# Linear attention on TensorE regrouped into column tiles of 32, with the rounding of the phases on ScalarE

**Profiler page.** One profiled execution on the slowest core, in us unless ns is written; L12 is line 12 of the kernel. 1 busy time (PEld: TensorE's weight loads), 2 busy tenths in 40 slices (PEclk: granted clock), 3 DMA queues, 4 the chain that ended last, 5 costly groups with the idle time before them and its releaser, 6 DMA issues.

```text
span 1127.5 us, 36418 instructions
## 1 busy us (share of the span) xinstructions
PE 1067.2 (95%) x14142; PEld 980.1 (87%) x14142; DVE 811.5 (72%) x1807; ACT 507.4 (45%) x955; POOL 445.2 (39%) x473
## 2 busy tenths in 40 slices
PE   4799999999999928899999999999999999999998
PEld 2588888888887817899999999999999999999998
DVE  6879999999998888856865865865864864874222
ACT  7767777777776333224324324313323323323422
POOL 6556665656566327613303403403403402502501
PEclk9989999999999958999999999999999999999999
DMA  6434334444443153030030030030030030030000
GB/s 134 80 65 87 80 79 90 91 91 91 91 91 79 39 168 133 29 129 6 21 120 12 21 114 18 21 112 21 21 112 21 21 112 21 14 119 21 15 8 22
DMA packets 163610, 73.74 MB, mean 65 GB/s; under 512 B 140016, under 2 KB 158192, under 8 KB 163568
## 3 DMA queue, kind: packets, MB, share of 16 engines
q1 hardware_dynamic: 160496, 63.73, 21.7%
q0 software_dynamic: 3072, 9.44, 2.6%
HBM read 63.71 MB, written 9.44 MB: 65 GB/s over the span
## 4 chain that ended last, share of the span: by engine, by line
PE 89%; DVE 5%; issue 2%; DMA 2%; ACT 1%; SPq 0%; POOL 0%; DVEq 0%; ACTq 0%; POOLq 0%
PE tb L2271 27%; PE acc L1887 7%; PE acc L1889 7%; PE acc L1888 7%; PE ps_t L864 4%; PE ps_u L908 4%; PE ps_s L934 2%; PE ps_s L923 2%; PE tb L1887 2%; PE tb L1889 2%; PE tb L1888 2%; PE ps_y L967 2%; PE ps_y L973 2%; PE ps_r L897 2%; PE ps_s L955 1%
## 5 line engine op out<-in xcount | busy, mean ns | idle before, releaser
L2082 ACT CAST ab_high<-ab 128x384 fp32r<-128x384 f32 x95 | 48.8, 514 | 222.4 <-DVE ab L2167 206.3
L2167 DVE TENSOR_TENSOR ab<-tb,a_sb 128x384 f32<-128x384 f32 x95 | 52.9, 557 | 97.4 <-PE tb L2271 92.0
L1935 POOL TENSOR_TENSOR w_low<-w1s,w_high 128x384 fp32r<-128x384 f32 x64 | 65.7, 1036 | 144.2 <-ACT w_high L2020 144.2
L1860 POOL DMA_INDIRECT xg<-x_rows,tok_next x24 | 25.0, 1040 | 211.9 <-issue 209.2
L2271 PE MATMUL tb<-x_high,wb_high 128*128 128x384 f32 x288 | 99.6, 346 | 0.0
L1887 PE MATMUL acc<-wo_high,ab_high 128*128 128x384 f32 x288 | 98.1, 341 | 0.1
L2271 PE MATMUL tb<-x_high,wa_high 128*128 128x384 f32 x288 | 97.4, 338 | 0.0
L1889 PE MATMUL acc<-wo_high,ab_low 128*128 128x384 f32 x288 | 97.4, 338 | 0.0
L1888 PE MATMUL acc<-wo_low,ab_high 128*128 128x384 f32 x288 | 97.0, 337 | 0.0
L2072 ACT COPY a_sb<-tb 128x384 f32<-128x384 f32 x96 | 46.1, 480 | 112.8 <-PE tb L2271 112.8
L2271 PE MATMUL tb<-x_high,wb_low 128*128 128x384 f32 x288 | 96.6, 335 | 0.0
(11 more groups left out here) (382 smaller groups left out, 3025.1 us busy)
## 6 DMA issues: line engine op xcount, KB each, us to landing
w1s<-in_moe_w SPq DMA_DIRECT2D x8, 1536.0 KB
w2s<-in_moe_w SPq DMA_DIRECT2D x8, 1152.0 KB, 9.4
a_re_in<-in_a_re SPq DMA_DIRECT2D x30, 192.0 KB, 3.2
a_im_in<-in_a_im SPq DMA_DIRECT2D x30, 192.0 KB, 3.7
qk<-in_q SPq DMA_DIRECT2D x24, 192.0 KB, 2.8
qk<-in_k SPq DMA_DIRECT2D x24, 192.0 KB, 3.3
vv<-in_v SPq DMA_DIRECT2D x48, 96.0 KB, 3.0
x_rows<-ysb SPq DMA_DIRECT2D x24, 192.0 KB, 3.0
```

The source lines that it names most:

```text
L1935: nc.gpsimd.tensor_tensor(w1p[1][:, f % NW1, :, :], w1_tile(f), w1p[0][:, f % NW1, :, :].bitcast(F32), ALU.subtract).then_inc(s["w1_low"], 1)
L2082: nc.scalar.copy(abp[0][:, f % 2, :], ab[:, f % 2, :]).then_inc(s["ab_high"], 1)
L2167: nc.vector.tensor_tensor(ab[:, f % 2, :], tb[(2 * f + 1) % 4][:, 0:CAP], a_sb[:, f % 2, :], ALU.mult).then_inc(s["ab_made"], 1)
```

**Old kernel.**

- median of three executions: 1127.0 us (1123.74 to 1127.07)
- span of the profiled execution: 1127.5 us
- attention's steady part: about 50 to 365 us
- experts: from about 430 us
- PE busy, whole span: 1067.2 us (95%)
- VectorE busy: 811.5 us (72%)
- ScalarE busy: 507.4 us (45%)
- GpSimd busy: 445.2 us (39%)

**Computes.**

```python
def _attn_ref(q, k, v, a_re, a_im):          # (4, 8, 768, 48) each
    mag = np.sqrt(a_re * a_re + a_im * a_im)
    scale = np.minimum(mag, 0.999) / (mag + 1e-06)
    a_re_n, a_im_n = (a_re * scale, a_im * scale)
    for t in range(S):                        # S_re, S_im: 48 x 48 per head, from zero
        new_re = ar * S_re - ai * S_im
        new_im = ar * S_im + ai * S_re
        kv = np.einsum('bhd,bhe->bhde', k[:, :, t], v[:, :, t])
        S_re, S_im = (new_re + kv, new_im)
        y[:, :, t] = np.einsum('bhd,bhde->bhe', q[:, :, t], S_re)

def reference(**kwargs):
    attn_out = _attn_ref(**attn_kwargs)
    x = np.ascontiguousarray(attn_out.transpose(0, 2, 1, 3)).reshape(B * S, H * D)
    x = _moe_ref(x=x, **moe_kwargs)           # gate, capacity 384 per expert, 8 experts, relu(x @ w1[e]) @ w2[e]
    return _moe2_ref(x=x, **moe2_kwargs)      # ((x @ w_a) * (x @ w_b)) @ w_out
```

**Change tried.**

- The products of `gram_near`, `sum_y` (with `sum_values` and `sum_queries`) and `sum_spans` used two column tiles of the array, 64 columns each; now they use four of 32 columns, with twice as many matmuls. `gram_near` then covers only the diagonal blocks of 32 tokens, and its moving operand has 32 columns, not 64; the moving operands of the other two keep 48 and 66 columns.
- The whole turns of the phases were made by VectorE (`tensor_scalar`), which then subtracted them in a second operation. Now ScalarE makes the rounded sum (`whole_turns`), and VectorE subtracts in one operation, with the sign of the phase turned; `last_row` and the scale of the sine carry the other sign.
- In `body` the order on TensorE, ScalarE and VectorE is another: `gram32` stands behind `gram16` for both halves, `turn_y` stands ahead of `add_to_state`, `sum_logits` behind `sum_ends`, the copy to `xt` ahead of the sines, `angle` ahead of `first_step`, and `mask` ahead of the `first_step` of an odd pass.

```diff
@@ -234,7 +236,7 @@
         select(pool, tri_turns[:], [[1, P]], 0, -1)
         step(pool, nc.gpsimd.memset(tri_half[:], 0.5))
         select(pool, tri_half[:], [[1, P]], 0, -1)
-        step(pool, nc.gpsimd.memset(last_row[:], 1.0))
+        step(pool, nc.gpsimd.memset(last_row[:], -1.0))
         select(pool, last_row[:], [[0, P]], -(P - 1), 1)
         pool.sem_inc(const_made, 1)
...
@@ -690,10 +693,15 @@
                 act.sem_inc(act_pass, 1)
                 nc.scalar.activation(im2[:], of_pair(im_in, parity), ACT.Square).then_inc(s["im_squared"], 1)
+            def whole_turns(m, i):
+                act.wait_ge(s["summed"], after("summed", m, i + 1))
+                nc.scalar.activation(turns[:], ps_e1[:, 0:HD], ACT.Identity, bias=to_whole[:, 0:1]
+                                     ).then_inc(s["turns_made"], 1)
+
             def half_sines(i, done):
                 act.wait_ge(s["reduced"], after("reduced", 0, i + 1))
                 nc.scalar.activation(cos_sin[:, i, 0, :], phase[:, i, :], ACT.Abs).then_inc(first_abs, 1)
-                nc.scalar.activation(cos_sin[:, i, 1, :], phase[:, i, :], ACT.Sin, scale=TWO_PI)
+                nc.scalar.activation(cos_sin[:, i, 1, :], phase[:, i, :], ACT.Sin, scale=-TWO_PI)
                 act.wait_ge(first_abs, i + 1)
                 nc.scalar.activation(cos_sin[:, i, 0, :], cos_sin[:, i, 0, :], ACT.Sin, scale=-TWO_PI,
                                      bias=half_pi[:, 0:1]).then_inc(done, 1)
@@ -704,7 +712,7 @@
                 nc.scalar.activation(cos_sin[:, :, 0, :], phase[:], ACT.Abs).then_inc(s["cos_abs"], 1)
             def sines(m):
-                nc.scalar.activation(cos_sin[:, :, 1, :], phase[:], ACT.Sin, scale=TWO_PI)
+                nc.scalar.activation(cos_sin[:, :, 1, :], phase[:], ACT.Sin, scale=-TWO_PI)
             def cosines(m):
                 act.wait_ge(s["cos_abs"], after("cos_abs", m))
@@ -778,27 +786,25 @@
                 inverse(2)
                 to_trig()
                 sines(1)
+                act.wait_ge(const_made, 3)
             def body(late, mid, pre, prep):
                 u, m1, m2, m3, m4, parity, other, it = prep
-                if mid:
-                    copy_turned(mid[0], 0)
+                copy_turned(mid[0], 0)
                 if late[1] == 0:
-                    copy_logits(back_one(act, late[0]))
                     cosines(m1)
                 if u == 0:
                     arctan(m2)
                 if late[1] == 0:
                     to_exp()
-                if pre:
-                    decays(*pre)
-                if late[1] == 1:
-                    copy_logits(back_one(act, late[0]))
+                decays(*pre)
+                copy_logits(back_one(act, late[0]))
                 if u == 1:
                     square_re(m4, parity)
                     square_im(m4, parity)
-                if mid:
-                    copy_turned(mid[0], 1)
+                copy_turned(mid[0], 1)
+                if u is not None:
+                    whole_turns(m2, u)
                 if u == 1:
                     inverse(m3)
                 if u == 0:
@@ -814,15 +820,13 @@
                     span_decays(*pre, 0)
                 if u == 1:
                     phase_size(m2)
-                if pre:
-                    span_decays(*pre, 1)
+                span_decays(*pre, 1)
+                act.wait_ge(s["x_turned"], after("x_turned", late[0]))
+                nc.scalar.copy(xt[:], ps_e0[:, 0:HD].rearrange("p (n t) -> p n t", n=3)
+                               ).then_inc(s["xt_copied"], 1)
                 if u == 1:
                     to_trig()
                     sines(m2)
-                if late:
-                    act.wait_ge(s["x_turned"], after("x_turned", late[0]))
-                    nc.scalar.copy(xt[:], ps_e0[:, 0:HD].rearrange("p (n t) -> p n t", n=3)
-                                   ).then_inc(s["xt_copied"], 1)
             def finish():
                 copy_turned(G - 1, 0)
@@ -880,8 +884,9 @@
                 bank = (ps_e0, ps_e1)[hf]
                 for hl in range(HH):
                     at = u * HD + (HH * hf + hl) * D
-                    for r in (0, IM):
-                        mm = nc.tensor.matmul(bank[r:r + IM, hl * NSPAN:(hl + 1) * NSPAN], log_all[:, at:at + IM],
+                    for r in range(0, P, TILE):
+                        cols = slice(at + r % IM, at + r % IM + TILE)
+                        mm = nc.tensor.matmul(bank[r:r + TILE, hl * NSPAN:(hl + 1) * NSPAN], log_all[:, cols],
                                               spans[:], start=True, stop=True, tile_position=(0, r))
                 mm.then_inc(s["spans_summed"], 1)
@@ -918,9 +923,10 @@
                 pe.wait_ge(s["k_copied"], after("k_copied", g, hf + 1))
                 pe.wait_ge(s["masked"], after("masked", g, 1, back=1))
                 for h in heads(hf):
-                    for j in range(0, P, C):
-                        ts = slice(j, j + C)
-                        mm = nc.tensor.matmul(ps_s[ts, h * C:h * C + C], kd[:, h, ts], qd[:, h, ts],
+                    for j in range(0, P, TILE):
+                        ts = slice(j, j + TILE)
+                        at = h * C + j % C
+                        mm = nc.tensor.matmul(ps_s[ts, at:at + TILE], kd[:, h, ts], qd[:, h, ts],
                                               start=True, stop=True, tile_position=(0, j))
                 mm.then_inc(s["gram_near"], 1)
@@ -962,38 +968,37 @@
                 pe.wait_ge(s["logits_copied"], after("logits_copied", g, 1, back=1))
                 for h in range(H):
                     hs = slice(h * D, h * D + D)
-                    for j in range(NJ):
-                        ts = slice(C * j, C * j + C)
-                        nc.tensor.matmul(ps_y[ts, hs], qs[:, u, h, ts], state[:, u, j, h, :], start=(h == 0),
-                                         stop=False, tile_position=(0, C * j), skip_group_check=True)
+                    for r in range(0, P, TILE):
+                        ts = slice(r, r + TILE)
+                        nc.tensor.matmul(ps_y[ts, hs], qs[:, u, h, ts], state[:, u, r // C, h, :], start=(h == 0),
+                                         stop=False, tile_position=(0, r), skip_group_check=True)
                 for h in range(H):
                     hs = slice(h * D, h * D + D)
-                    for j in range(NJ):
-                        ts = slice(C * j, C * j + C)
-                        mm = nc.tensor.matmul(ps_y[ts, hs], scores[:, h, :], vv[:, u, h, j, :],
-                                              start=False, stop=(h == H - 1), tile_position=(0, C * j),
-                                              skip_group_check=True)
+                    for r in range(0, P, TILE):
+                        mm = nc.tensor.matmul(ps_y[r:r + TILE, hs], scores[:, h, r % C:r % C + TILE],
+                                              vv[:, u, h, r // C, :], start=False, stop=(h == H - 1),
+                                              tile_position=(0, r), skip_group_check=True)
                 mm.then_inc(s["y_summed"], 1)
             def sum_values(g, u, bank, heads, first=None, last=None):
                 pe.wait_ge(s["masked"], after("masked", g))
...
@@ -1052,46 +1057,33 @@
             def body(late, mid, pre, prep):
                 u, m1, m2, m3, m4, parity, other, it = prep or (None,) * 8
-                if mid:
-                    turn(mid[0], 0)
-                if late:
-                    sum_logits(back_one(pe, late[0]))
-                if pre:
-                    sum_mids(*pre, m1)
-                    sum_ends(*pre)
-                if mid:
-                    gram_near(mid[0], 0)
-                    gram8(mid[0], 0)
-                    gram16(mid[0], 0)
-                    turn(mid[0], 1)
-                    gram32(mid[0], 0)
-                if late and u == 0:
-                    sum_y(*late)
+                turn(mid[0], 0)
+                pe.wait_ge(s["xt_copied"], after("xt_copied", back_one(pe, late[0])))
+                sum_mids(*pre, m1)
+                sum_ends(*pre)
+                sum_logits(back_one(pe, late[0]))
+                gram_near(mid[0], 0)
+                gram8(mid[0], 0)
+                gram16(mid[0], 0)
+                gram32(mid[0], 0)
+                turn(mid[0], 1)
                 if m2 is not None:
                     sum_phase(m2, u, pre)
-                if late and u != 0:
-                    sum_y(*late)
-                if mid:
-                    gram_near(mid[0], 1)
-                if pre:
-                    pe.wait_ge(s["decays_made"], after("decays_made", pre[0]))
-                    sum_spans(*pre, 0)
-                if mid:
-                    gram8(mid[0], 1)
-                    add_to_state(*mid, 0)
-                if pre:
-                    if u is not None:
-                        pe.wait_ge(s["reduced"], after("reduced", m2, u + 1))
```

(72 more changed lines are left out.)

**After the run.** Change in run time: +12.7%.

The changed kernel took 1270.18 us (median of four, 1267.19 to 1270.59), the kernel before 1126.03 us beside it: ratio 1.1274, 95% interval 1.1255 to 1.1293, so 144 us slower.

What follows compares the result with a forecast made beforehand. The prediction took TensorE to bound attention: 0.64 us saved a pass, 14 us in 22 passes, plus 1 us at start and finish, gave 1127 - 15 = 1112 us, 1101 to 1127 in 8 of 10 cases.

Steps and rivals of the forecast that it cites:

- removes array time and adds instructions: TensorE in attention's passes: products on four column tiles save 0.64 us a pass, 14 us in 22 passes.
- strongest way to slower: Late whole_turns makes sum_spans hold TensorE 1 us a pass; 22 - 7 = 15 us lost, 1142 us; slower by over 0.3%: 0.10.
- the three terms: Halves of sum_y, gram_near and sum_spans on TensorE: savings of 0.16, 0.09 and 0.07 us, each twice a pass.
- the 0.64 us of the sum: TensorE time saved in each attention pass by the three regrouped products together, 14 us in 22 passes.
- estimate of 12 to 17 ns a record on four tiles: Regrouped products on TensorE: 12, 12 and 17 ns a record, against 29, 29 and 39 on two tiles.
- TensorE bounds attention: From 50 to 365 us PE is busy 309.0 of 315 us, VectorE 288.3, ScalarE only 233.1.
- let VectorE follow: VectorE loses one operation of 0.545 us a pass, falling to about 13.2 us, under TensorE's new 14.1 us.
- The new order was put at nothing: Reordered body should cost nothing; the handover from TensorE through ScalarE to VectorE is longer, but other products stand between.
- The rival of the prediction: ScalarE's in-order list delays whole_turns, so sum_spans holds TensorE 1 us a pass: 1142 us; slower by over 0.3%: 0.10.

**Why the prediction was wrong.**

**The main cause: TensorE's list of instructions for the loop no longer stayed on the core.** The doubled matmuls make it 2154 instructions where it had 1641, and it was loaded again in every iteration: 124 instruction packets in the whole run instead of 28, ten in each iteration instead of none. TensorE stood still inside its streams with nothing to wait for but instructions, 61 of 250 us, and its granted clock was 0.84 in that stretch instead of 1.00, because it dropped to the lower of its levels behind the gaps. One pass took 21.26 us instead of 14.83, and by the loop's end the changed kernel was 123 us behind, of the 144 us lost. That the cause is the length, and not what the instructions do, is shown from both sides. The kernel before with one small product issued twice, no regrouping at all and as many instructions (2153), took 1315.3 us and loaded 120 packets. The whole changed kernel with that product cut to a few matmuls (scores at a distance of 8 left out, 1658 instructions) took 1118.7 us with 29 packets and a granted clock of 1.00. The bound lies between 1658, which stayed, and 1770, which was loaded again (near scores alone on four tiles, 1211.2 us). Where a list begins inside a packet was not varied, so the bound is one of these programs and no exact size.

**The step that failed: the instructions were priced by their time in the array alone.** The prediction said that the change "removes array time and adds instructions", and then worked out the array time. Its strongest way to slower let the doubled instructions take back half of the saving, 7 us; they cost over a hundred. The profile of the kernel before had the sign of it: 28 instruction packets in 1127 us, and in its trace none in the loop behind the first iteration. So the list was staying on the core, and whether it would with 128 matmuls more, 512 instructions, was the question to ask.

**The products did get faster, more than predicted.** Of the three terms, by differences of starts in the changed kernel: one half of the sum of y takes 0.67 us (209.20 - 208.53), foretold 0.77, before 0.93; a half of the span sums 0.43 us (212.63 - 212.20), foretold 0.55, before 0.62; a half of the near scores 0.28 us (245.67 - 245.39), foretold 0.38, before 0.47. The last two starts, from the timeline of PE:

```profile
245.39 0.46 PE L929 MATMUL ps_s<-qd,kd 112*32 112x32 f32 x32
245.67 0.74 PE L940 MATMUL ps_s<-x 112*8 112x8 f32 x64
```

That is 1.3 us a pass, twice the 0.64 us of the sum. So the estimate of 12 to 17 ns a record on four tiles was too high; measured were 9 to 13 ns. The Trainium skill, "TensorEngine Tiling (Array Packing)" (section "Key Properties"), says that different tiles can load weights and multiply in parallel. The rates here agree: 29 ns a record with two tiles (near scores and sums of y), 9 to 10.5 ns with four.

**"TensorE bounds attention" was only half right.** The prediction let VectorE follow because its busy time, 13.2 us, fitted into a pass of 14.1 us. The 13.2 us were right: 232.15 of 250 us at 14.20 us a pass, in the changed kernel with the scores at a distance of 8 left out. The new order was put at nothing. With the products back on two tiles, it and the rounding on ScalarE alone brought the pass from 14.83 to 14.37 us; taking over 2 us more of TensorE's work from each pass (four tiles, and the scores at a distance of 8 left out) brought it only to 14.20. TensorE then stood idle 29 of 250 us, 21 of them waiting for VectorE and 7 for ScalarE. So even without the reloading the regrouping would have given little: with that other work left out as well, the whole kernel gained 3.7 us over the one with two tiles. That VectorE, 93% busy, sets the pass is read from these waits; no run with less work on VectorE tests it.

**The handover through ScalarE did not hold TensorE.** The rival of the prediction, a late `whole_turns`, did not come about: with the products back on two tiles the kernel with this handover and this order took 1122.4 us, 0.37% less than before (interval 0.18 to 0.55%). The loop's 0.46 us a pass is 9 us in 20 passes; the code behind the loop gave 4.7 us of it back (781.6 us to the end of the program instead of 776.9). Order and handover were not run apart from each other.

**What stays open.** Of the 144 us, 123 lie before the end of the attention loop (474.0 us after, 350.6 before, by its last branch); the pass is 6.43 us longer, but the first iteration, in which both kernels load the list, ended only 8 us later (91.8 instead of 83.6 us). From there to the end of the program (1268.8 and 1127.5 us) it is 794.8 us instead of 776.9, 18 us more. That stretch grew with the number of TensorE's instructions between this loop and the next: 776.9 us with 2723 (before), 779.4 with 2840 (changed, scores at a distance of 8 left out), 781.6 with 3008 (two tiles everywhere), 784.7 with 3202 (near scores alone on four), 786.0 with 3264 (sums of y alone on four) and 794.8 with 3586 (changed). TensorE shows issue gaps of 1.5 to 2.8 us there in the changed kernel, but longer lists and other work were not taken apart in it. How the loss divides between missing instructions and clock wasn't separated either, since the second follows the first in every run; why the old kernel with that product repeated loses 45 us more than the changed one at the same length, of which its added work is an estimated 24, wasn't tried.

**What to carry to other kernels.**

Before adding instructions to a loop, count the instructions of that engine's list in one iteration, and look at the instruction queue's packets: none inside the loop, behind its first iteration, meant here that the list stayed on the core, and the room that is left has to be known before products are split into smaller ones. When PE shows "issue" gaps in the middle of a group of equal matmuls, look at that queue before looking at semaphores. And before paying for TensorE's time, check how full the next engine is: here, with one at 93%, nearly nothing was gained.

**What the runs showed of the hardware.**

- The cost has a step. From 1658 to 1770 instructions in TensorE's loop list the packets went from 29 to 112 and the pass from 14.20 to 18.65 us; a quarter of the added length brought more than half of the loss. Beyond the step the pass still grows with the length, to 19.56 us at 1898 and 21.26 at 2154 instructions.
- The Trainium skill, "Runtime: NRT & Kernel Launch" (section "Instruction fetch mechanics"), gives TensorE's instruction memory as 128 KiB or 2048 instructions, filled in blocks of 16 KiB, each of 256. The packets agree in size (2.03 MB in 124, 16 KB each). By that figure 1770 instructions would fit, and they did not stay: for instructions of a loop the measured bound, between 1658 and 1770, decides. Counted in packets the two need not contradict each other: every list that was loaded again took nine or ten packets an iteration, even the one of 1770, and nine blocks of 256 are an estimated 2304 instructions, more than that figure. How many packets a list that stays takes up was not seen. The same section calls the cost of crossing a block "mostly hidden"; here it was not, with 61 us of gaps in 250 us of a loop that was loaded again.
- In the changed kernel the gaps stand behind its shortest instructions. The 256 instructions of the two halves of the sum of y start within 1.35 us (209.88 - 208.53, two for each of 128 records), while the loads of instructions around them, each of about as many, came 2 to 5 us apart and took 0.9 to 1.3 us each. That the streams outran the loads is inferred from this; no run slowed a stream down.
- Around the second gap the data DMAs were dense too. The row is the changed kernel's busy time by engine, whose last two numbers are the DMA share and GB/s.

```profile
213.50:216.60 3.10, 0.11 (x14) 0.02 (x3) 2.25 (x3) 0.69 (x1) 0.00 (x0) 0.72 0.67 151
```

Whether the instruction packets were held up by that traffic was not tried.
